# Attention heads: the row maxima are placed into the operand by ScalarE, six copies a head, and two ScalarE steps change their place

## The diff under test

`place_maxima` moves from DVE (one multiplication of the broadcast maxima with the broadcast identity) to ACT (six copies of 6x128, each scaled with a column of the identity). It runs behind the last Exp of each head. `high_parts` of the next pair moves from an odd head, between the Exps of tile 0 and tile 1, to the end of the even head before it, behind the placed maxima. `weights_scaled` moves from ahead of the Exps of tile 2 to behind them, right before `weights_high`. The first placement stands on ACT ahead of the loop.

```diff
-            def place_maxima(h):        # on dve
-                dve.wait_ge(s_mt, h + 1)
-                dve.tensor_tensor(A1[h % SETS][MAXROW:ROWS, :].rearrange("p (j q) -> p j q", j=TILES),
-                                  PS[0:TILES, RB, 0:P].unsqueeze(1).broadcast_to([TILES, TILES, P]),
-                                  ident[0:TILES, 0:TILES].unsqueeze(2).broadcast_to([TILES, TILES, P]),
-                                  ALU.mult).then_inc(s_mc, 1)
...
             maxima(0)
-            maximum(1, 0)
-            dve.wait_ge(s_zeros, SETS)
-            place_maxima(0)
-            for j in range(1, TILES - 2):
+            for j in range(TILES - 2):
                 maximum(1, j)
...
                     attended(h - 1)
-                if h + 1 < HEADS:
-                    place_maxima(h + 1)
...
+            def place_maxima(h):        # on act
+                act.wait_ge(s_mt, h + 1)
+                if h < SETS:
+                    act.wait_ge(s_zeros, SETS)
+                for j in range(TILES):
+                    m = fn(A1[h % SETS][MAXROW:ROWS, j * P:(j + 1) * P], PS[0:TILES, RB, 0:P], ACT.Copy,
+                           scale=ident[0:TILES, j:j + 1])
+                m.then_inc(s_mc, 1)
...
             high_parts(1)
+            place_maxima(0)
...
             for h in range(HEADS):
                 weights_of(h, 0, 0)
                 weights_of(h, 0, 1)
-                if h % 2 == 1 and h // 2 + 2 < PAIRS:
-                    high_parts(h // 2 + 2)
                 weights_of(h, 1, 0)
                 weights_of(h, 1, 1)
-                weights_scaled(h)
                 weights_of(h, 2, 0)
                 weights_of(h, 2, 1)
+                weights_scaled(h)
                 if h == HEADS - 1:
                     act.wait_ge(s_rows0, 16 * (HEADS - 1))
                 weights_high(h)
...
                 for kt in (3, 4, 5):
                     weights_of(h, kt, 0)
                     weights_of(h, kt, 1)
+                if h + 1 < HEADS:
+                    place_maxima(h + 1)
+                if h % 2 == 0 and h // 2 + 2 < PAIRS:
+                    high_parts(h // 2 + 2)
```

## The computation

```python
mask = q_bucket[:, :, :, None] == k_bucket[:, :, None, :]      # buckets from the signs of q@proj, k@proj
scores = scale * np.matmul(q, k.transpose(0, 1, 3, 2))          # 2 x 8 heads, 768 x 768, depth 64
scores = np.where(mask, scores, -1000000000.0)
scores = scores - np.max(scores, axis=-1, keepdims=True)
attn = np.exp(scores)
attn = attn / (np.sum(attn, axis=-1, keepdims=True) + 1e-09)
out = np.matmul(attn, v)
# then a softmax-gated layer (1536 x 512 x 1024) and a mixture of 8 experts with one expert for a row
```

## Baseline

| | |
|---|---|
| median of 3 runs | 635.11 us (634.82 to 636.43) |
| the profiled execution, its own time | 635.33 us |
| its span in the trace | 633.5 us |
| PE busy | 582.5 us (92%) |
| DVE busy | 388.0 us (61%) |
| ACT busy | 286.2 us (45%) |
| POOL busy | 228.8 us (36%) |
| share of PE in the chain that ended last | 82% |
| Exp of one half tile, 128x384, ACT (L1234) | 491 ns, 192 of them |
| scaling and rounding of a weight piece, 128x512, ACT (L1253, L1257) | 726 and 649 ns |
| high part of q or k, 128x768, ACT (L1249) | 845 ns |
| place_maxima, 6x768, DVE (L827) | 950 ns |

### One profiled run, no edit

How to read it: one execution, slowest core, us unless ns; L and a number is a source line. 1 busy time by engine, 2 the same in 40 slices (tenths; PEclk the granted TensorE clock), 3 DMA queues, 4 the chain that set the end, 5 groups by cost and what they waited for, 6 DMA issues and landing times.

```text
span 633.5 us, 9797 instructions
## 1 busy us (share of the span) xinstructions
PE 582.5 (92%) x2896; PEld 436.8 (69%) x2897; DVE 388.0 (61%) x626; ACT 286.2 (45%) x446; POOL 228.8 (36%) x164
## 2 busy tenths in 40 slices
PE   2789999999999999999999999967999999999983
PEld 0565565565655656788888887855888888888862
DVE  3756787887878736545457677664655564664420
ACT  1254555466554654232544436433446455455310
POOL 4277788887988774100010302110010010001010
PEclk9998999999999999999999999968999999999997
DMA  6798485966859730999000205547665665572100
GB/s 186 162 245 222 124 235 151 266 160 188 226 145 260 255 113 0 305 370 353 6 0 1 84 1 177 157 144 238 192 218 176 200 250 192 182 243 90 33 6 32
DMA packets 49146, 104.32 MB, mean 165 GB/s; under 512 B 7501, under 2 KB 10445, under 8 KB 49104
## 3 DMA queue, kind: packets, MB, share of 16 engines
q1 hardware_dynamic: 41536, 91.57, 46.7%
q10 hardware_dynamic: 5328, 5.91, 3.8%
q0 software_dynamic: 2240, 6.31, 2.6%
HBM read 52.15 MB, written 32.62 MB: 134 GB/s over the span
## 4 chain that ended last, share of the span: by engine, by line
PE 82%; ACT 4%; DMA 4%; DVE 3%; issue 3%; SPq 2%; ACTq 1%; POOL 0%; DVEq 0%; POOLq 0%
PE PS L539 10%; PE PS L527 6%; PE PS L666 5%; PE PS L668 5%; PE PS L667 5%; PE PS L726 5%; PE PS L728 4%; PE PS L727 4%; PE PS L507 4%; PE PS L528 4%; PE PS L612 3%; PE PS L570 3%; PE PS L572 3%; PE PS L571 3%; PE PS L614 3%; PE PS L613 3%
## 5 line engine op out<-in xcount | busy, mean ns | idle before, releaser
L1234 ACT ACTIVATE at_PT<-PS 128x384 f32<-128x384 f32 x192 | 84.6, 491 | 99.6 <-PE PS L528 99.0
L1498 POOL TENSOR_TENSOR at_acc<-at_acc,at_PT 128x768 f32<-128x768 f32 x64 | 107.9, 1685 | 11.9 <-ACT at_PT L1234 6.5
L814 DVE TENSOR_REDUCE sb_nm<-PS 128x1 f32<-128x768 f32 x96 | 90.1, 955 | 22.3 <-PE PS L507 19.4
L1164 DVE TENSOR_TENSOR at_W<-at_raw,at_W 128x2048 f32 (+1 forms) x28 | 63.0, 2288 | 42.5 <-ACT at_W L1323 40.2
L1557 POOL DMA_INDIRECT out<-at_yb,sb_to x16 | 15.8, 985 | 188.0 <-DVE at_yb L1176 188.0
L527 PE MATMUL PS<-at_A,at_B 102*128 102x384 f32 x192 | 75.2, 392 | 8.1 <-ACT at_PT L1234 8.1
L539 PE MATMUL PS<-at_PT,at_V 128*64 128x385 f32 x384 | 69.9, 498 | 2.3 <-ACT at_PT L1234 2.3
L1323 ACT ACTIVATE at_W<-at_raw 128x2048 f32 (+1 forms) x32 | 59.8, 1907 | 23.1 <-issue 23.1
L528 PE MATMUL PS<-at_A,at_B 128*128 128x384 f32 x192 | 66.7, 347 | 0.0
L835 DVE RECIPROCAL at_rec<-at_rec 128x128 f32<-128x128 f32 x48 | 42.9, 927 | 38.2 <-ACT at_rec L1240 38.2
L507 PE MATMUL PS<-at_B,at_A 76*128 76x384 f32 x192 | 57.3, 387 | 6.8 <-DMA at_B<-at_HB 4.8
(11 more groups left out here) (168 smaller groups left out, 1090.4 us busy)
## 6 DMA issues: line engine op xcount, KB each, us to landing
at_raw<-w SPq DMA_DIRECT2D x32, 1024.0 KB, 6.0
rows_by_expert<-at_blank SPq DMA_DIRECT2D x5, 2570.0 KB, 24.2
rows_by_expert<-at_empty SPq DMA_DIRECT2D x4, 1542.0 KB, 7.4
at_A<-at_H SPq DMA_DIRECT2D x32, 192.0 KB, 2.7
rows_by_expert<-at_empty SPq DMA_DIRECT2D x11, 514.0 KB, 4.9
at_B<-at_H SPq DMA_DIRECT2D x28, 192.0 KB, 3.6
at_stg<-w_solu SPq DMA_DIRECT2D x16, 256.0 KB, 4.2
at_XS<-rows_by_expert ACTq DMA_DIRECT2D x16, 256.0 KB, 2.6
```

The lines of the kernel that those rows point to most:

```text
L814: dve.tensor_reduce(nm[:, col:col + 1], slot(h, j), AX.XY, ALU.max, negate=True).then_inc(s_nm, 1)
L1234: fn(PT[:, kt, g, 0:HALF], PS[:, STB + g, 0:HALF], ACT.Exp, scale=SCALE).then_inc(s_exp, 1)
L1498: pool.tensor_tensor(total, PT[:, 0, :, 0:HALF] if kt == 1 else total, PT[:, kt, :, 0:HALF], ALU.add).then_inc(s_acc, 1)
```

## A guess before measuring

PE was taken to bound attention, losing time only where ACT or DVE returns a bank late. 635.1 - 5.7 + 6.8 + 0.5 = 636.7 us; predicted 636.5 us, between 631.5 and 640.5.

## Measured

The edit cost 0.69% of the run time.

The changed kernel takes 639.46 us (median of 5 runs, 638.2 to 640.36) where the kernel before takes 635.08 us on the same chip (also of 5 runs, 633.91 to 636.43): 4.4 us more, a ratio of 1.0069 with a 95% interval of 1.0056 to 1.0083. The profiled execution took 639.46 us.

A forecast was written before the change was run, and what follows sets the result against it.

The forecast's parts named there:

- the two mechanisms: In attention, PE's idle ahead of tile 1's products in odd heads removed (5.7 us gained); values delayed by later scaling (6.8 us lost).
- the gain: High parts moved behind the last Exp spare PE 0.87 us ahead of tile 1's products in odd heads: about 5.7 us.
- the loss: Scaling behind tile 2's Exps delays the sums' eviction, DVE's chain and the values: some 0.45 us in 15 heads, 6.8 us.
- some catching up: About 0.1 us in each of six pairs, within the 5.7 us gained by moving the high parts.
- The copies cost nothing: Six copies on ACT, about 0.25 us each, fit with the high parts (1.5 + 1.6 us) into the 3.54 us gap.
- The 0.5 us allowed for the first placement: At the start, the first placement of the maxima, six instructions for one, may cost 0.5 us.
- The other side: Values wait for PE itself, or DVE's chain has slack: small loss, about 630.5 us; faster by over 0.3% given 0.27.

## Looking back

### Why the prediction was right, and where it was not

The forecast was 636.5 us, slower by 1.4 us; measured was 639.46 us, slower by 4.4 us. The direction and one of the two mechanisms held; the way in which they add up did not. Luck had a part in it: the gain came out 5.2 us smaller than forecast and the loss 3.4 us smaller, and these two errors partly cancel. (The forecast's own terms add up to 636.7 us, not 636.5, and six pairs at 0.87 + 0.1 us are 5.8, not 5.7; neither matters here.)

**The main cause.** Of the 3.66 us by which attention ends later, 3.4 us are late values. The scaling of the weight piece, moved behind the Exps of tile 2 on ACT, delays the eviction of the sums, and through it DVE's three inversions and the output write for which the next values wait on PE. Made alone in the kernel before, that one move lengthens the attention stage by 6.7 us and the kernel from 635.25 to 639.50 us; undone alone in the changed kernel, it brings 639.46 down to 636.02 us. The gain that should have outweighed most of it, from moving the high parts, was taken back almost whole by a wait of another kind (below).

**The cost of one late head was sized rightly, the number of heads was not.** The forecast said 0.45 us a head, because DVE works without a pause from the eviction to the write and the values start 0.15 us behind it; measured were 0.48 us. It charged this to 15 heads, 6.8 us. In the changed kernel seven heads pay it, 7 x 0.48 = 3.4 us: the even ones from 2 to 12, and 13. In the odd heads with high parts to fetch, the sums on PE are late for another reason: in the odd head shown above they end at 160.14, and ACT is through with the scaling and rounding at 160.22, so its later order hardly shows.

**The gain was taken at full, and this is the step that failed.** The forecast had the two high parts (1.58 us of rounding on ACT), moved into the gap behind the last Exp, give back PE's idle 0.87 us in an odd head, with some catching up: 5.7 us in six pairs. The gap was wide enough, and that wait did go. In five odd heads another one of 0.84 us stands one tile later, so that some 0.5 us of the 5.7 are left. With the high parts done earlier, GpSimd's subtractions start 2.5 us earlier against the same head's Exps: they began 1.75 us behind the first Exp's start before, and begin 0.76 us ahead of it after. Before, they started 0.06 us behind DVE's small masking step (128x6); now they are under way when it begins, and it takes 1.21 us instead of 0.17; the hash bits follow on DVE, and the sums on PE wait for them, since both use one PSUM bank. The forecast followed only ACT's queue and PE's, not what an earlier result would start on GpSimd. Each half was shown in the changed kernel: with the hash bits taken ahead of the masking step, the sums waited no longer; with GpSimd's subtractions moved back instead, the step took 0.17 us again in those heads. With the hash bits first and the scaling at its old place, a pair of heads took 25.73 us against 26.74 before, and the kernel 630.31 us: so the predicted 1 us a pair is there, once nothing takes it back.

**What an odd and an even head add up to.** In the changed kernel a pair takes 27.14 us against 26.74 before: 0.48 us lost in the even head, some 0.1 us gained in the odd one. Over the stage: about 0.5 us ahead of the first late head, 7 x 0.48 = 3.4 us for the late values, less 5 x 0.1 us, gives 3.4 of the 3.66 us by which attention ends later; the remaining 0.3 us lie in the last two heads and were not followed.

**The copies cost nothing, as forecast.** Six of them take 1.60 us (1.5 estimated), beside the values on PE. With DVE placing the maxima again, the kernel took 639.86 us. The 10 us of work that left DVE were not on the path. The 0.5 us allowed for the first placement happen to agree with the 0.47 us by which the first values that wait for a write start late (57.43 against 56.96 us). But with the scaling alone moved, DVE still placing, they start at 57.43 too, and with the copies on ACT and the scaling at its old place at 56.66. So the copies aren't shown to be the source; what moves the start of the stage was not followed.

**The other side** that was named, 630.5 us if the values had slack against DVE's chain, would have needed a chain with a few tenths to spare. The eviction of an even head ended 0.57 us later against PE's turn of the maxima, and the gap grew by 0.48 us: 0.1 us was there to spare.

### What to carry to other kernels

When work is moved into an idle stretch of its engine, follow also what its result sets going on other engines, and which short instructions there it will now run beside: here the gain of 0.87 us was paid back as 0.84 us one tile further on. Small side work on an engine (here 0.7 us of scaling) is free in one place and costs its delay in every round in the next, if a chain without slack begins behind it. A change with several parts should be priced one part at a time: here one part alone cost 6.7 us of the stage, one was worth about nothing until another queue was reordered, and one made no difference. The order of two starts can matter though no semaphore ties them: the short step and the subtractions stood 0.06 us apart in the kernel before, and nothing in the program kept them in that order.

### What the runs showed of the hardware that was not expected

**A DVE instruction with two SBUF inputs was held by GpSimd.** The masking step reads the same SBUF tile as both of its tensor inputs (128x6). It took 0.17 us in all heads of the kernel before, and between 0.81 and 1.74 us wherever a 128x768 operation of GpSimd was running when it began and had 0.8 us or more left. It then ended 0.02 or 0.03 us behind that operation (158.58 against 158.56, 156.91 against 156.88, 170.27 against 170.25), in all 30 such steps of six kernels. Where the operation of GpSimd started 0.05 or 0.06 us behind it, it took 0.17 us. The inversions, with one SBUF input, took 893 to 953 ns all the while that GpSimd was adding, and 894 to 953 ns where it was not. By the Trainium skill, "GPSIMD Engine Reference", section Specifications, GpSimd shares its SBUF interfaces with VectorE and contends with DVE instructions that have two SBUF inputs or run in a two-port mode. The trace agrees, and its ends show the form: the short one waits until the long one has ended.

**A third of the columns took more than two thirds of the time.** A 6x128 copy out of PSUM with a scale per partition took 341 ns (the median) against 490 ns for a 128x384 Exp, and six took 1.60 us, an overlap of (6 x 0.341 - 1.60) / 5 = 0.09 us each. The Trainium skill, "ScalarE: Activation LUTs", section What ACT_TABLE_LOAD costs, gives 186 ns + 0.833 ns for an element, 93 ns more for a pointer operand, and an overlap of 93 ns. By these figures one copy would take 386 ns, an estimate; the overlap agrees, and the measured 341 ns decides for the length.

**Parts of the later stages ran at another granted clock from one execution to another.** None of these edits touches what follows attention, yet the time from L612 to the end of the span lay between 375.2 us (the scaling alone moved) and 378.1 us (the changed kernel), with 377.5 us in the kernel before. These are single executions, and runs of one kernel scatter too: 23 of the kernel before lay between 633.04 and 635.87 us. Where the experts begin, PE stalls for up to 3.15 us at once (near 420 us in the kernel before), and the granted clock behind that is below 1.00, a mix of its two levels, 2.4 and 1.2 GHz; the share of each differed. The stretch from 400 to 450 us in the kernel before, the changed one and the one with the hash bits first (the granted clock is the third number from the end):

```profile
400.00:450.00 50.00, 39.78 (x179) 32.66 (x179) 28.75 (x75) 18.11 (x22) 6.04 (x5) 0.86 0.55 170
```

```profile
400.00:450.00 50.00, 38.84 (x175) 31.88 (x174) 28.65 (x74) 19.61 (x23) 5.04 (x4) 0.83 0.52 170
```

```profile
400.00:450.00 50.00, 40.44 (x189) 33.20 (x188) 30.08 (x77) 20.11 (x26) 6.04 (x5) 0.90 0.58 185
```

At half the clock, a mean of 0.86, 0.83 and 0.90 over 50 us stands for about 14, 17 and 10 us at the lower level (an estimate), and the time behind L612 was 377.5, 378.1 and 375.3 us.

Near the end of the span it is the same, for the changed kernel and for the one with the scaling alone moved. In both, PE had idled for 2.64 or 2.65 us until 620.43:

```profile
620.00:625.00 5.00, 4.57 (x13) 3.65 (x14) 0.88 (x3) 0.00 (x0) 0.98 (x1) 0.66 0.15 57
```

```profile
620.00:625.00 5.00, 4.57 (x20) 3.83 (x21) 0.88 (x3) 0.00 (x0) 0.98 (x1) 1.00 0.16 59
```

At a clock of 1.00 the second has 20 matmuls on record in that stretch, the first 13 at 0.66. Of the 4.2 us between the spans of the changed kernel and the one before, 3.66 us lie ahead of L612 and 0.5 us behind it. That is why the marks of the attention stage, and not the medians alone, carry the accounts above. What decides whether the clock falls behind such a stall, and for how long, was not tested.
